# A gated scan and two MLPs on one core: the passage from the first to the second pair of tiles reordered, up-weights of MLP 2 split a step sooner, the last step's products put at its head

## The edit

It has six parts.

1. Units of pair 0: the four scans of pair 1 move to units 6, 7, 8 and 8, `t_sums` to 9, 9, 10 and 11, `split_x` to units 10 to 13, on DVE and (the casts) on ACT. `split_w_in(0..4)` stays in units 5 to 13, but on ACT behind `unit_split`; `split_w_in(5)` leaves unit 15 for step 0, 6 goes from step 0 to step 2, 7 from step 2 to step 4.
2. Step 0: `split11(0)` waits for 15 units in place of 16. `copy_sums(0, 0, 0)` on ACT and DVE's `copy_sums(0)` run ahead of step 0; ACT's copies of `y_ps[1]` run behind `split11(0)` and ahead of `extra(0)`.
3. SP: `load_scan(2)` and `store(0)` come before `load_w_in(6)`.
4. Pair 5: the up-weights of MLP 2 are split in p = 1 to 7 of pair 5 and p = 0 of pair 6, one step sooner; the down-weights stay. SP issues `load_w_out(i)` and then `load_w_in(i + 1)`.
5. Step 87: TensorE does its A11, A12, S1, S2, S4 and S3 first, then down11(86), A22, down12(86), down22(86), down21(86) and the four of step 87. ACT and DVE get orders of their own; the split operands of step 87 are written into the free buffers `x_hi[0]`, `x_lo[0]`.
6. The last stores: tile 1 as before, tile 0 in two DMAs of 256 KB, one for each k; k = 0 is copied by ACT when its own last matmul is done (`last_sums`), k = 1 by DVE.

```diff
@@ load and store order, SP
-            for i in range(1, H - 1):
+            for i in range(1, H - 2):
                 load_w_in(i)
...
                 if r == PAIRS - 1:
                     load_mid(r + 1)
+                    load_w_in(H)
                     for i in range(H, 2 * H):
-                        load_w_in(i)
                         load_w_out(i)
+                        if i + 1 < 2 * H:
+                            load_w_in(i + 1)
                         if i == H + 1:
                             store(r - 1)
...
-                if r == 1:
-                    load_w_in(H - 1)
                 if r != PAIRS - 1:
                     store(r - 1)
+                if r == 1:
+                    load_w_in(H - 2)
+                    load_w_in(H - 1)
-            store(R - 1)
-            sp.wait_ge(stored, 2 * R * DMA)
+            for k in range(K):
+                sp.wait_ge(y_copied[1][k], R)
+            sp.dma_start(out_h[:, :, tokens(R - 1, 1)], result[:, 1, :, :]).then_inc(stored, DMA)
+            sp.wait_ge(y_copied[0][0], R)
+            sp.dma_start(out_h[:, 0, tokens(R - 1, 0)], result[:, 0, 0, :]).then_inc(stored, DMA)
+            sp.wait_ge(y_copied[0][1], R)
+            sp.dma_start(out_h[:, 1, tokens(R - 1, 0)], result[:, 0, 1, :]).then_inc(stored, DMA)
+            sp.wait_ge(stored, (2 * R + 1) * DMA)
@@ ACT, split11
                 if s == 0:
-                    sc.wait_ge(down0_done, UNITS)
+                    sc.wait_ge(down0_done, UNITS - 1)
+                elif s == STEPS - 1:
+                    sc.wait_ge(m4_done, STEPS - H)
@@ ACT, the last step (DVE has one of its own)
+            def last_step(s):
+                from_hidden21(s - 1)
+                snap1(s)
+                one_minus21(s - 1)
+                snap5(s)
+                snap2(s)
+                split_w(s - 1)
+                split21(s - 1)
+                from_hidden11(s)
+                from_hidden_w(s)
+                split11(s)
+                from_hidden21(s)
+                one_minus21(s)
+                split_w(s)
+                split21(s)
@@ ACT and DVE, extra
-                if s in (0, 2):
-                    split_w_in(H - 2 + s // 2)
+                if s in (0, 2, 4):
+                    split_w_in(H - 3 + s // 2)
+                if r == PAIRS - 1 and p >= 1:
+                    split_w_in(H + p - 1)
+                if r == PAIRS and p == 0:
+                    split_w_in(2 * H - 1)
                 if r == PAIRS - 1 and p >= 2:
-                    split_w_in(H + p - 2)
                     split_w_out(H + p - 2)
@@ ACT, step
                 split11(s)
+                if s == 0:
+                    copy_sums(0, 1, 0)
+                    copy_sums(0, 1, 1)
                 extra(s)
...
-                if s % H == 0:
+                if s % H == 0 and s > 0:
@@ ACT, units
-                if i >= UNITS - GROUPS:
-                    split_x(1, i - (UNITS - GROUPS) + 1)
-                if i >= 5 and i % 2:
-                    split_w_in((i - 5) // 2)
+                if 10 <= i < 10 + GROUPS:
+                    split_x(1, i - 9)
...
                 unit_split(i)
+                if 5 <= i < UNITS - 1 and i % 2:
+                    split_w_in((i - 5) // 2)
+            copy_sums(0, 0, 0)
@@ DVE, behind unit i (scan_input behind 5 and 6 stays)
-                if 7 <= i < 11:
-                    scan(1, (i - 7) % 2, (i - 7) // 2)
-                if i == 10:
+                if i == 6:
+                    scan(1, 0, 0)
+                if i == 7:
+                    scan(1, 1, 0)
+                if i == 8:
+                    scan(1, 0, 1)
+                    scan(1, 1, 1)
                     save_carry(1)
...
+                if 10 <= i < 10 + GROUPS:
+                    split_x(1, i - 9)
+                if 5 <= i < UNITS - 1 and i % 2:
                     split_w_in((i - 5) // 2)
@@ TensorE, the last step
+            def last_step(s):
+                a = a_ps[s % 2]
...
+                product(s, A11, B11, a, True).then_inc(m1_done, 1)
+                product(s, A12, B21, b_ps, True).then_inc(m2_done, 1)
+                product(s, S1, T1, c_ps, True).then_inc(m5_done, 1)
+                product(s, S2, T2, a, False).then_inc(m6_done, 1)
+                product(s, S4, B22, c_ps, False).then_inc(m3_done, 1)
+                product(s, S3, T3, a, False).then_inc(m7_done, 1)
+                down11(s - 1)
+                pe.wait_ge(c22_ready, s + 1)
+                product(s, A22, T4, a, False).then_inc(m4_done, 1)
+                down12(s - 1)
+                down22(s - 1)
+                down21(s - 1)
+                down11(s)
+                down12(s)
+                down22(s)
+                down21(s)
```

More of the change, by code:

```diff
@@ L619, in _ @@
                 unit_split(i)
-            for s in range(STEPS):
+                if 5 <= i < UNITS - 1 and i % 2:
+                    split_w_in((i - 5) // 2)
+            copy_sums(0, 0, 0)
+            for s in range(STEPS - 1):
                 step(s)
[L622 to L626, removed]
+            last_step(STEPS - 1)
             copy_sums(R - 1, 1, 0)
             copy_sums(R - 1, 1, 1)
-            copy_sums(R - 1, 0, 0)
+            copy_last(BANK)
         @block.vector
@@ L931, in unit_after, with copy_last @@
                     scan_input(1, i - 5)
-                if 7 <= i < 11:
-                    scan(1, (i - 7) % 2, (i - 7) // 2)
-                if i == 10:
+                if i == 6:
[5 more added lines that the diff above has]
+                    scan(1, 1, 1)
                     save_carry(1)
-                if i == 11:
+                if i == 9:
                     t_sums(1, 0)
                     t_sums(1, 1)
[L939 to L945, removed]
-                    split_w_in((i - 5) // 2)
+                if i in (10, 11):
+                    t_sums(1, i - 8)
+                if 10 <= i < 10 + GROUPS:
+                    split_x(1, i - 9)
+                if 5 <= i < UNITS - 1 and i % 2:
+                    split_w_in((i - 5) // 2)
+            def last_step(s):
+                act_w(s - 1)
+                add11(s)
+                act21(s - 1)
+                add12(s)
+                split_w(s - 1)
+                add22(s)
+                split21(s - 1)
+                expm1_11(s)
+                act11(s)
+                expm1_w(s)
+                act_w(s)
+                split11(s)
+                act21(s)
+                split_w(s)
+                split21(s)
+            def copy_last(n):
+                ve.wait_ge(stored, 2 * DMA * (R - 1))
+                ve.wait_ge(out_done, 4 * STEPS)
+                nc.vector.tensor_copy(result[:, 0, 1, 0:n], y_ps[0][1][:, 0:n]).then_inc(y_copied[0][1], 1)
             ve.wait_ge(bound_loaded, DMA)
@@ L970, in _ @@
                 unit_after(i)
-            for s in range(STEPS):
+            copy_sums(0)
+            for s in range(STEPS - 1):
                 step(s)
[L973 to L978, removed]
+            last_step(STEPS - 1)
+            copy_last(BANK)
         @block.tensor
@@ L1002, in sums @@
                     last = nc.tensor.matmul(out, w_out_lo[:, p, at], hi, start=False, stop=(p == H - 1 and j == 1))
+                    if mark and k == 0:
+                        last.then_inc(last_sums, 1)
                 return last
@@ L1030, in unit_down @@
                         pe.wait_ge(w_out_ready, p + 1)
-                    last = sums(2 * (i % 2) + j, p, j, t, N0)
+                    last = sums(g_hi, g_lo, 2 * (i % 2) + j, p, j, t, N0)
                 if 1 in blocks:
@@ L1044, in down @@
                     pe.wait_ge(w_out_ready, H + p + 1)
-                sums(i, p, j, t, n).then_inc(out_done, 1)
+                sums(*g_of(s), i, p, j, t, n, s == STEPS - 1 and i == 3).then_inc(out_done, 1)
             def down11(s):
```

43 lines of the change are left out of this document (31 added, 12 removed).

## The program it belongs to

```python
sig = 1.0 / (1.0 + np.exp(-f_logit))
f = lower_bound + (1.0 - lower_bound) * sig
for t in range(S):
    h = f[:, t] * h + (1 - f[:, t]) * x[:, t];  y[:, t] = h
h1 = y @ w_in1;   y1 = np.maximum(0.01 * h1, h1) @ w_out1
h2 = y1 @ w_in2;  out = np.where(h2 > 0, h2, np.exp(np.minimum(h2, 0)) - 1) @ w_out2
```

## The kernel as it stood

| what | value |
|---|---|
| executions | 1038.42, 1036.3, 1039.3 us |
| the profiled execution, its own time | 1039.38 us |
| its span | 1037.6 us |
| TensorE (PE) busy | 1016.8 us, 98% |
| DVE busy | 863.5 us, 83% |
| ACT busy | 615.4 us, 59% |
| POOL busy | 55.6 us, 5% |
| TensorE's granted clock, 40 slices of 26 us | 9999899999 and then 9 throughout |
| mean DMA rate | 41 GB/s |

### Profiler output for the unedited kernel

One profiled execution on the slowest core, in us unless ns is written; L12 is line 12 of the kernel. 1 busy time (PEld: TensorE's weight loads), 2 busy tenths in 40 slices (PEclk: granted clock), 3 DMA queues, 4 the chain that ended last, 5 costly groups with the idle time before them and its releaser, 6 DMA issues.

```text
span 1037.6 us, 12494 instructions
## 1 busy us (share of the span) xinstructions
PE 1016.8 (98%) x4374; PEld 819.3 (79%) x4374; DVE 863.5 (83%) x1122; ACT 615.4 (59%) x949; POOL 55.6 (5%) x69
## 2 busy tenths in 40 slices
PE   8998799999999999999999999999999999999997
PEld 5886588788788878878888888888888888888886
DVE  7777688788788888879998888888888888888775
ACT  5654445545544544556676675766666766666564
POOL 0232100000000000003330000000000000000000
PEclk9999899999999999999999999999999999999999
DMA  5400400300210110012230020011011011001001
GB/s 197 144 21 21 139 1 1 122 0 1 83 40 1 53 70 1 0 59 82 61 121 3 1 79 1 0 41 42 1 41 42 1 41 41 0 1 41 1 1 40
DMA packets 24814, 42.41 MB, mean 41 GB/s; under 512 B 2224, under 2 KB 13488, under 8 KB 24752
## 3 DMA queue, kind: packets, MB, share of 16 engines
q1 hardware_dynamic: 24176, 41.36, 11.6%
q10 hardware_dynamic: 576, 0.26, 0.1%
HBM read 29.16 MB, written 12.45 MB: 40 GB/s over the span
## 4 chain that ended last, share of the span: by engine, by line
PE 86%; DVE 4%; DMA 3%; ACT 2%; POOL 2%; issue 2%; SPq 1%; ACTq 0%; DVEq 0%
PE y_ps L1000 16%; PE y_ps L1002 15%; PE y_ps L1001 15%; PE a_ps L993 8%; PE a_ps L991 8%; PE a_ps L992 8%; PE c_ps L993 4%; PE c_ps L991 4%; PE c_ps L992 4%; PE b_ps L993 2%; PE b_ps L991 2%; PE b_ps L992 2%; DMA f_in<-f_logitT 1%; DMA w_in_raw<-w_in 1%; ACT g_hi L399 1%
## 5 line engine op out<-in xcount | busy, mean ns | idle before, releaser
L1000 PE MATMUL y_ps<-g_hi,w_out_hi 128*128 128x512 f32 (+1 forms) x768 | 303.7, 395 | 9.3 <-ACT result L520 3.5
L1001 PE MATMUL y_ps<-g_lo,w_out_hi 128*128 128x512 f32 (+1 forms) x768 | 302.1, 393 | 0.0
L1002 PE MATMUL y_ps<-g_hi,w_out_lo 128*128 128x512 f32 (+1 forms) x768 | 301.9, 393 | 0.0
L1000 PEld LDWEIGHTS y_ps<-g_hi,w_out_hi 128*128 128x128 f32 x768 | 144.6, 188 | 47.4 <-DVE g_lo L816 5.4
L1002 PEld LDWEIGHTS y_ps<-g_hi,w_out_lo 128*128 128x128 f32 x768 | 144.7, 188 | 33.2
L1001 PEld LDWEIGHTS y_ps<-g_lo,w_out_hi 128*128 128x128 f32 x768 | 144.7, 188 | 32.4
L502 ACT CAST g_hi<-e 128x1024 fp32r<-128x1024 f32 (+1 forms) x88 | 92.0, 1046 | 111.3 <-DVE e L797 109.2
L991 PE MATMUL a_ps<-x_hi,w_in_hi 128*128 128x512 f32 (+1 forms) x352 | 139.0, 395 | 4.4 <-DVE c L759 2.9
L993 PE MATMUL a_ps<-x_hi,w_in_lo 128*128 128x512 f32 (+1 forms) x352 | 138.8, 394 | 0.0
L992 PE MATMUL a_ps<-x_lo,w_in_hi 128*128 128x512 f32 (+1 forms) x352 | 138.7, 394 | 0.0
L816 DVE TENSOR_TENSOR g_lo<-e,g_hi 128x1024 fp32r<-128x1024 f32 (+1 forms) x88 | 107.2, 1218 | 7.0 <-ACT g_hi L502 2.4
(11 more groups left out here) (96 smaller groups left out, 1513.4 us busy)
## 6 DMA issues: line engine op xcount, KB each, us to landing
f_in<-f_logitT SPq DMA_DIRECT2D x10, 512.0 KB, 5.0
x_in<-xT SPq DMA_DIRECT2D x10, 512.0 KB, 6.4
mid<-result SPq DMA_DIRECT2D x10, 512.0 KB, 3.5
x_in<-mid SPq DMA_DIRECT2D x5, 1024.0 KB, 5.1
outT<-result SPq DMA_DIRECT2D x10, 512.0 KB, 2.8
w_in_raw<-w_in SPq DMA_DIRECT2D x32, 128.0 KB, 2.3
result<-w_out SPq DMA_DIRECT2D x8, 256.0 KB, 4.4
w_out_raw<-w_out SPq DMA_DIRECT2D x8, 256.0 KB, 3.2
```

Of the source, the lines that this page charges most:

```text
L1000: nc.tensor.matmul(out, w_out_hi[:, p, at], hi, start=(p == 0 and j == 0), stop=False)
L1001: nc.tensor.matmul(out, w_out_hi[:, p, at], lo, start=False, stop=False)
L1002: last = nc.tensor.matmul(out, w_out_lo[:, p, at], hi, start=False, stop=(p == H - 1 and j == 1))
```

## Expected

TensorE, busy 98% of the span, bounds the kernel, so only its waits can be won: 10.7 (passage) + 0.8 (pairs 5, 6) + 0.9 (end) = 12.4 us, giving 1027.0 or 1026.0; forecast 1026.5, range 1023.0 to 1031.0.

## Timing with the edit

Change in run time: -1.1%.

The changed kernel takes 1026.85 us (median of four executions, 1026.0 to 1027.44), the kernel before in the same series 1037.81 (1036.3 to 1039.3): a ratio of 0.9891, 95% interval 0.9876 to 0.9905, so 10 to 13 us faster. The forecast was 1026.5. The profiled execution took 1026.0 us, its span is 1023.5 us.

What follows compares the result with a forecast made beforehand.

Steps and rivals of the forecast that it cites:

- passage, to S4 of step 1: Late units of pair 0 through step 0 to product S4 of step 1: 10.7 us shorter, new waits subtracted.
- wait of step 1 for `snap1`: Step 1: TensorE wants snap1(1) at 105.4, ACT has it done at 106.9, a new wait of 1.5 us.
- wait of step 1 for down12's low part: Step 1: g_lo of split_w(0) ready at 108.85, down12 wants it at 107.65, 1.3 us more wait.
- steps 41 and 42: Pairs 5 and 6: step 41 loses a 1.09 us split_w_in, so the 1.12 us wait at 550.71 nearly goes: -1.0.
- price of the load order in pair 5: Steps 35 to 38: up-weights' loads and POOL's sums come some 1.1 us later, costing TensorE 0.2 us.
- A22 of the last step waits: Step 87: A22 follows S3 by one down11 while DVE does split_w(86) and add22; 0.65 us of wait.
- smaller stores: Span's end: 256 KB stores in place of 512 KB may save 0 to 0.6 us; 0.2 taken.
- copy_sums of tile 0 is done before snap1(0): the 3.5 us go: Step 0: tile 0's copies end before snap1(0) at 94.1, so TensorE's 3.5 us wait for the copies goes.
- SP issues pair 2's loads at 89: Step 0: SP issues these loads at 89, some 12 us before tanh.
- cost nothing: Units 5 to 15: moved scans are covered, g_lo coming 1.8 to 3.7 us before wanted; no cost to TensorE.
- POOL's sums: Rival, up-weights' loop: sums slow beside DVE; moderately 1.7 us, 1028.2 (chance 0.10), or ending slower, 1046 (0.02).
- The clock: Rival, step 1: two new waits make the clock fall, costing 2.7 us, so 1029.2; chance 0.15.

Runs made afterwards that it cites:

- extra_ahead: The changed kernel with ACT's two copies of tile 1's sums behind extra(0) in place of ahead of it; 1023.73 us, ratio 0.9857 to the kernel before.
- copies_undone: The changed kernel with the four copies of pair 0's sums back at the end of step 0 on ACT and DVE; one execution 1024.54 us.
- sp_order_undone: The changed kernel with SP issuing load_w_in(6) ahead of load_scan(2) and store(0) again; passage 39.03 us, one execution 1034.37 us.
- passage_alone: The changed kernel with the weights of MLP 2 and the last step as before; 1029.1 us, ratio 0.9907 to the kernel before.
- mid_undone: The changed kernel with the up-weights of MLP 2 split as before; one execution 1030.06 us.
- end_undone: The changed kernel with the last step and its stores as before, one store for each tile; one execution 1026.19 us.
- scan_undone: The changed kernel with scans, t_sums and splits of pair 1 at their old units, ACT's new order kept; one execution 1027.03 us.
- act_order_undone: The changed kernel with ACT casting the up-weights ahead of the unit's own cast again, scans at their new places; one execution 1030.36 us.
- extra_ahead_scan_undone: extra_ahead with scans, t_sums and splits of pair 1 at their old units; passage 28.79 us, one execution 1025.38 us.
- pool_6: The changed kernel with six more unused sums on POOL in each of rounds 1 to 4 of the up-weights; one execution 1040.07 us.

## Review

### Why the prediction was right, point by point

**The total.** 12.4 us were summed; the change's own places in the trace hold 12.6, the interval of the ratio 10 to 13. The medians differ by 11.0 us, and that 1026.5 is only 0.35 off is in part luck: it was counted from 1038.9, and a fourth execution of the kernel before at 1037.2 brought its median to 1037.8. The two spans differ by 14.1 us, 1.0 of it pace, which the forecast didn't have. Term by term (the two waits of step 1 are inside the passage):

| term | forecast | trace |
|---|---|---|
| passage, to S4 of step 1 | 10.7 | 10.6 |
| wait of step 1 for `snap1` | 1.5 | 1.26 |
| wait of step 1 for down12's low part | 1.3 | 1.01 |
| steps 41 and 42 | 1.0 | 1.26 |
| price of the load order in pair 5 | 0.2 | under 0.1 |
| A22 of the last step waits | 0.65 | 0.49 |
| end of TensorE's work | 0.7 | 0.77 |
| smaller stores | 0.2 | 0.0 |

**Step 1: right, and its chain is shown** by extra_ahead: take the copies out of the way and both waits go.

**"copy_sums of tile 0 is done before snap1(0): the 3.5 us go": right that they go, wrong in the cause.** copies_undone has the old place and waits 1.25 us, and its passage is 1.1 to 1.6 us shorter. What held up the copies before was ACT's queue ahead of them: the cast of `split_w_in(6)` waited 1.80 us for POOL, until 107.82, and the second `tanh` 1.22 us for its load. The step without which the rest of the passage is worth 1 us is one to which the prediction gave a single sentence ("SP issues pair 2's loads at 89"): sp_order_undone gives back all but one of the 10.6 us. The reason is an interaction within the change: `split_w_in(5)` now lies in step 0, so a `load_w_in(6)` ahead of the scan's load would hold that back until 103.98. What `split_w_in(6)` leaving step 0 is worth by itself no run tells.

**Units 5 to 15: "cost nothing" right to 0.5 us, the cover near in one profile and gone in another.** I gave g_lo of units 9, 11, 12, 13 and 14 a cover of 2.8, 2.6, 1.9, 2.9 and 1.8 us. In passage_alone, with the same instructions up to there, it is 2.5, 2.0, 1.6, 2.5 and 1.5, 0.3 to 0.6 less than forecast. In the changed kernel's profile it is 1.0, 0.3, 0.1, 1.0 and 0.1, where 0.1 means that TensorE was waiting: for unit 12, g_lo ends at 82.74 and TensorE takes it at 82.80, the 0.23 us named above. From the timeline of the changed kernel:

```profile
26.01 1.51 SPq L254 DMA_DIRECT2D c<-w_in  x1
...
32.14 1.06 ACT L428 ACTIVATE f_in<-f_in 128x1024 f32<-128x1024 f32 x1 [2.92 <-DMA f_in<-f_logitT]
...
78.77 0.69 DVE L686 TENSOR_TENSOR w_in_lo<-w_in_raw,w_in_hi 128x512 fp32r<-128x512 f32 x1
81.58 1.16 DVE L722 TENSOR_TENSOR g_lo<-e,g_hi 128x960 fp32r<-128x960 f32 x1 [0.46 <-ACT g_hi L414]
...
82.80 0.48 PE L1073 MATMUL y_ps<-g_hi,w_out_hi 128*128 128x480 f32 x1
```

Most of the difference between the two profiles comes from ahead of the first moved instruction. One issue on SP took 1.51 us in the changed kernel's profile and 0.43 in passage_alone, so the load of pair 1's f landed late and its first `tanh` on ACT started at 32.14 in place of 31.07; ACT and DVE stayed 1.1 us behind from there on (w_in_lo at 78.77 against 77.68). The rest is TensorE's faster pace, by which unit 14 starts at 80.05 in place of 80.65. Why that issue took longer is open.

The loop of the up-weights, 8.5 us by itself, went on at 11.4 to 11.6 us for three rounds (w_in_lo at 44.3, 55.7, 67.3, 78.8): POOL was no longer what it waited for, but w_in_lo stood behind DVE's own work, with no idle time ahead of it.

**POOL's sums, and the page "SBUF — State Buffer" of the Trainium skill** (section "SBUF: two separate sides"), by whose rule they get slower beside DVE's two-input operations: the trace agrees in kind. A sum takes 1.38 us at 83.89, beside a leaky ReLU of 1.41 at 83.53, and 0.46 at 85.34, while DVE is idle. The rounds took 5.0, 5.0, 4.4 and 3.7 us against 4.5, 4.4, 4.1 and 4.4 before, and TensorE paid nothing for it.

**The store.** It is 3.4 us from the last copy to the end with either size. The Trainium skill's page "DMA: Bandwidth & Descriptors" (section on the anatomy of one DMA) would have given 0.6 us by bytes, an estimate from its figures, which are for DMAs issued by GpSimd, while these stores come from SP. The measurement decides.

**The clock: the rival's chance was too low, its price too high.** I gave it 0.15 and 2.7 us. Of eight profiles with two waits of 1.0 to 1.3 us in step 1 (the changed kernel, passage_alone, mid_undone, end_undone, scan_undone, act_order_undone, extra_ahead_scan_undone, pool_6) it fell in three. In passage_alone and mid_undone that cost 1.4 to 1.6 us, with 7 and 6 matmuls at the lower clock, not 14. The mean granted clock of each execution tells more: it is 0.998 or less, as in these two, in one of the changed kernel's four executions (1027.44 us, the others 1026.0 to 1026.89) and in four of passage_alone's six. So the changed kernel is mostly, but not always, spared.

### What to carry to other kernels

When several waits hang on one event, undoing one part of a change says what that part is worth beside the others and no more: here the scan's place is worth 0 or 2.2 us, by what else holds the same queue. An engine that stands at a wait is idle for all that is queued behind it, so whatever doesn't depend on the wait goes ahead of it (2.3 us idle, 3 us won by moving one line). And a load's place in its issuing queue is part of each step's move: with the rest of the change in place, the wrong one gives back 9.6 of 10.6 us. Last, compare cover in more than one profile: here one issue that took 1.1 us longer took that much of it away.

### What the runs showed of the hardware that I had not expected

**Whether the clock falls is not settled by the program.** The changed kernel, passage_alone, mid_undone and end_undone have the same instructions up to step 1 and the same two waits to 0.03 us. In two of the four the granted clock fell to 0.50, in mid_undone before the second wait ended at 108.23 and in passage_alone behind it (108.7), in two it stayed at 1.00. What decides it is open.

**The 480-column matmul has two paces at the same granted clock.** Before it was 0.220 us. In the changed kernel, at clock 1.00 and with no wait in the list from unit 6 to 14, it is 0.218: the 168 matmuls of units 6 to 12 took 36.59 us, and 36.96 before.

```profile
37.72:85.52 47.80, 47.80 (x221) 40.86 (x220) 42.51 (x43) 27.75 (x44) 19.71 (x20) 1.00 0.10 28
```

The pace can change behind a wait: in the changed kernel it is 0.218 up to the end of unit 15 and 0.220 from 92.58 on, behind the short wait at 92.25. Steps 44 to 47 take 9.90 or 9.80 us each (9.60 in sp_order_undone), in a pattern that doesn't follow that of the units: end_undone has 0.218 in the units and 9.90 in the steps. Steps of 512 columns agree from trace to trace, at 10.50 us in MLP 2 (steps 49 to 85) and mostly 10.45 to 10.50 in MLP 1. The two paces of 480 columns made up 1.0 of the 14.1 us between the two spans. The cause is open; no run was made for it.
